# Scores of a linear attention built with all 128 keys stationary, merged into one matrix per chunk, with written-out loops

### Which function is being tuned?

```python
state = zeros(B, H, D, D)                       # B, H, S, D = 4, 8, 768, 48
for t in range(S):
    state = alpha[:, :, t, :, None] * state + einsum('bhd,bhe->bhde', k[:, :, t], v[:, :, t])
    y[:, :, t] = einsum('bhd,bhde->bhe', q[:, :, t], state)
x = y.transpose(0, 2, 1, 3).reshape(B * S, H * D)                 # 3072 x 384
h = x @ w_in;  x2 = (max(h, 0) + alpha_moe * min(h, 0)) @ w_out   # 384 -> 2048 -> 384
out = ((x2 @ w1) * (x2 @ w2) @ w3) @ w_out2                       # 384 -> 1024 -> 384
```

### Which lines change?

The stationary side of the scores becomes the 128 keys of a chunk, read from the loaded k, which is now decayed in place; the moving side stays the 64 queries of one level and side (two pieces for level 0). Each level's scores are copied under a mask into their place in one 128x128 matrix per chunk and head, and one product with V per chunk stands at the end of the pair. That makes 12 pieces a pair; masks go over 128x768 elements; ScalarE's copies of k and the loads of v_sets are gone. q, k, alpha, V, the products and the scores each have two buffers. All loops are written out.

```diff
...
-MASK_KINDS = LEVELS - 1
+MASK_KINDS = MASKED - 1
...
-        VSET_COLS = 2 * SETS * NC2 * HD
-        qka_sb = wc_raw[:, 0:3 * SEQ].rearrange("p (a b) -> p a b", a=3)
-        qw = even_x2_raw[:, 0:SEQ]
-
-        kw = [wc_raw[:, SEQ * (3 + n):SEQ * (4 + n)] for n in range(2)]
-        prod = even_x2_raw[:, SEQ:2 * SEQ]
-        vsets = wc_raw[:, 5 * SEQ:5 * SEQ + VSET_COLS]\
-            .rearrange("p (h a c d) -> p h a c d", h=2, a=SETS, c=NC2)
-        vs = sb("v_rows_sb", [P, 2, NC, HD], F32, ab_scope)
-
-
-        scores = [sb("scores_diagonal", [P, 2, 2 * NC2, HALF], F32, ab_scope)]
-        scores += [sb(f"scores{l}", [P, 2, NC2, HALF], F32, ab_scope) for l in range(1, LEVELS)]
+        QKA = 3 * SEQ
+        V_AT, V_COLS = 2 * QKA, 2 * NC * HD
+        qka_sb = [wc_raw[:, QKA * r:QKA * (r + 1)].rearrange("p (a b) -> p a b", a=3) for r in range(2)]
+        vs = [wc_raw[:, V_AT + V_COLS * r:V_AT + V_COLS * (r + 1)].rearrange("p (h c d) -> p h c d", h=2, c=NC)
+              for r in range(2)]
+        odd_work = sb("odd_pair_work", [P, 2 * SEQ], F32, ab_scope)
+        qw = [even_x2_raw[:, 0:SEQ], odd_work[:, 0:SEQ]]
+        prod = [even_x2_raw[:, SEQ:2 * SEQ], odd_work[:, SEQ:2 * SEQ]]
+        scores = [sb(f"scores{r}", [P, 2, NC, CHUNK], F32, ab_scope) for r in range(2)]
         ktr = sb("k_rows", [P, NC - 1, ROWS], F32, ab_scope)
-        state = sb("states", [P, NC - 1, HD], F32, ab_scope)
+        state = wc_raw[:, V_AT + 2 * V_COLS:V_AT + 2 * V_COLS + (NC - 1) * HD].rearrange("p (c d) -> p c d", c=NC - 1)
...
-        def score_sides(k):
-
-            return [(0, 0, 0, 0), (1, 0, 1, 1)] if k == 0 else [(0, k - 1, 0, 1)]
+        def score_columns(k):
+
+            return (0, k) if k < 2 else (k - 2, 1)
 
         def score_banks(k, two_sets):
 
             return sc_odd if two_sets and k % 2 == 1 else sc
 
...
         def qka_load(sp, p):
 
-            if due(LEVELS * (p - 1) + 1):
-                sp.wait_ge(s_qu, LEVELS * (p - 1) + 1)
-            if due(LEVELS * (p - 1) + 1):
-                sp.wait_ge(s_ku, LEVELS * (p - 1) + 1)
-            if due(LEVELS * (p - 1) + 1):
-                sp.wait_ge(s_pu, LEVELS * (p - 1) + 1)
-            if due(LEVELS * (p - 1) + 1):
-                sp.wait_ge(s_kr, LEVELS * (p - 1) + 1)
+            if due(2 * (p - 1)):
+                sp.wait_ge(s_tr, 2 * (p - 1))
             for h in range(2):
-                sp.dma_start(qka_sb[lane(h), :, :].rearrange("p a b -> p (a b)"),
-                             qka.rearrange("(n two) d x -> n two d x", two=2)[p, h]).then_inc(s_in, 16)
-
-        def vsets_load(sp, p):
-            if due(SCORES * p):
-                sp.wait_ge(s_pv, SCORES * p)
-            sp.dma_start(vsets[:, :, :, :, :].rearrange("p h a c d -> p (h a c d)"), vset[p]).then_inc(s_vset, 16)
+                sp.dma_start(qka_sb[p % 2][lane(h), :, :].rearrange("p a b -> p (a b)"),
+                             qka.rearrange("(n two) d x -> n two d x", two=2)[p, h]).then_inc(s_in[p % 2], 16)
 
         def vrows_load(sp, p):
-            if due(p):
-                sp.wait_ge(s_ktv, p)
-            sp.dma_start(vs[:, :, :, :].rearrange("p h c d -> p (h c d)"), vnat[p]).then_inc(s_vrow, 16)
+            if due(p - 1):
+                sp.wait_ge(s_pv, p - 1)
+            sp.dma_start(vs[p % 2][:, :, :, :].rearrange("p h c d -> p (h c d)"), vnat[p]).then_inc(s_vrow[p % 2], 16)
 
         def attention_sp_load(sp, p):
             qka_load(sp, p)
-            vsets_load(sp, p)
             vrows_load(sp, p)
...
         def attention_pe(pe, p, k, two_sets=False):
+            r = p % 2
             if k < SCORES:
-                l = k - 1
                 if k == 0:
-                    pe.wait_ge(s_in, 32 * (p + 1))
+                    pe.wait_ge(s_in[r], 32 * (p // 2 + 1))
                     if due(2 * p):
                         pe.wait_ge(s_kt, 2 * p)
                     if due((NC - 1) * p):
                         pe.wait_ge(s_st, (NC - 1) * p)
-                elif k == 1 or not two_sets:
+                elif not two_sets:
                     pe.wait_ge(s_mask, MASKED * p + k)
-                else:
+                elif due(MASKED * p + k - 1):
                     pe.wait_ge(s_mask, MASKED * p + k - 1)
-                if k == 1:
+                level, side = score_columns(k)
+                if k == 2:
                     pe.wait_ge(s_q0, p + 1)
-                if l >= 1:
-                    pe.wait_ge(s_qu, LEVELS * p + l)
-                    pe.wait_ge(s_ku, LEVELS * p + l)
-                    pe.wait_ge(s_kr, LEVELS * p + l)
-                through_gate(pe)
-                qq = qka_sb[:, 0, :] if k == 0 else qw[:, :]
-                for part, level, left, right in score_sides(k):
-                    for c2 in range(NC2):
-                        for par in range(2):
-                            for h in range(2):
-                                cols = chunk_cols(2 * c2 + par)
-                                if level == 0:
-                                    kk = halves(0, qka_sb[lane(h), 1, cols], left)
-                                else:
-                                    kk = kw[l % 2][lane(h), HALF * (2 * c2 + par):HALF * (2 * c2 + par + 1)]
-                                at = SLOT * part + HALF * c2
-                                mm = pe.matmul(score_banks(k, two_sets)[HALF * par:HALF * (par + 1), h, at:at + HALF],
-                                               kk, halves(level, qq[lane(h), cols], right), start=True, stop=True)
+                if level >= 1:
+                    pe.wait_ge(s_qu, LEVELS * p + level)
+                    pe.wait_ge(s_ku, LEVELS * p + level)
+                qq = qka_sb[r][:, 0, :] if k < 2 else qw[r]
+                for c in range(NC):
+                    for h in range(2):
+                        mm = pe.matmul(score_banks(k, two_sets)[:, h, HALF * c:HALF * (c + 1)],
+                                       qka_sb[r][lane(h), 1, chunk_cols(c)],
+                                       halves(level, qq[lane(h), chunk_cols(c)], side), start=True, stop=True)
                 mm.then_inc(s_rect, 1)
-            if 1 <= k <= SCORES:
-                j = k - 1
-                if j == 0:
-                    pe.wait_ge(s_vset, 16 * (p + 1))
-                    if due(2 * p):
-                        pe.wait_ge(s_yc, 2 * p)
-                if j < MASKED:
-                    pe.wait_ge(s_mask, MASKED * p + j + 1)
-                else:
-                    pe.wait_ge(s_scopy, p + 1)
-                through_gate(pe)
-                for part, level, left, right in score_sides(j):
-                    which = left if level == 0 else 1 + level
-                    for c2 in range(NC2):
-                        for n in range(2):
-                            for par in range(2):
-                                h = par ^ n
-                                steps = slice(HALF * par, HALF * (par + 1))
-
-                                mm = pe.matmul(halves(level, y_bank[par][lane(h), chunk_cols(c2)], right),
-                                               vsets[steps, h, which, c2, :],
-                                               score_tile(j)[steps, h, NC2 * part + c2, :],
-                                               start=(j == 0 and part == 0 and c2 == 0), stop=False,
-                                               skip_group_check=True)
-                mm.then_inc(s_pv, 1)
             if k == SCORES:
                 pe.wait_ge(s_ku, LEVELS * (p + 1))
-                pe.wait_ge(s_kr, LEVELS * (p + 1))
+                pe.wait_ge(s_scopy, p + 1)
                 for c in range(NC - 1):
-                    mm = pe.transpose(t_bank[c], kw[LEVELS % 2][0:ROWS, chunk_cols(c)], ident[0:ROWS, 0:ROWS])
+                    mm = pe.transpose(t_bank[c], qka_sb[r][0:ROWS, 1, chunk_cols(c)], ident[0:ROWS, 0:ROWS])
                     if c in (T_FIRST - 1, NC - 2):
                         mm.then_inc(s_tr, 1)
             if k == SCORES + 1:
                 pe.wait_ge(s_kt, 2 * (p + 1))
-                pe.wait_ge(s_vrow, 16 * (p + 1))
+                pe.wait_ge(s_vrow[r], 16 * (p // 2 + 1))
                 for c in range(NC - 1):
                     for h in range(2):
-                        mm = pe.matmul(u_bank[c][lane(h), :], ktr[:, c, lane(h)], vs[:, h, c, :],
+                        mm = pe.matmul(u_bank[c][lane(h), :], ktr[:, c, lane(h)], vs[r][:, h, c, :],
                                        start=True, stop=True)
                 mm.then_inc(s_ktv, 1)
             if k == SCORES + 2:
+                pe.wait_ge(s_mask, MASKED * (p + 1))
+                if due(2 * p):
+                    pe.wait_ge(s_yc, 2 * p)
+                for c in range(NC):
+                    for h in range(2):
+                        mm = pe.matmul(y_bank[c % 2][lane(h), chunk_cols(c // 2)], vs[r][:, h, c, :],
```

(196 more changed lines are left out.)

18 lines of the change are left out of this document (4 added, 14 removed).

### Where does the old version spend its time?

One profiled execution on the slowest core, in us unless ns is written; L12 is line 12 of the kernel. 1 busy time (PEld: TensorE's weight loads), 2 busy tenths in 40 slices (PEclk: granted clock), 3 DMA queues, 4 the chain that ended last, 5 costly groups with the idle time before them and its releaser, 6 DMA issues. The chain is left out here.

```text
span 1033.7 us, 29092 instructions
## 1 busy us (share of the span) xinstructions
PE 971.1 (94%) x11792; PEld 878.3 (85%) x11792; DVE 455.2 (44%) x796; ACT 282.2 (27%) x585; POOL 318.7 (31%) x363
## 2 busy tenths in 40 slices
PE   3878979999999989999999999999899999999998
PEld 2545568888888878888888899998899999999997
DVE  2545655555555545636546544343432223222321
ACT  1333332232222222222222222211332322322322
POOL 4324435445445525635544533232000000000000
PEclk9889889999999989999999999999899999999999
DMA  7656542332333222321422222010110110110000
GB/s 253 185 146 188 154 137 93 94 71 72 87 87 94 50 94 64 95 99 37 128 74 57 88 91 96 1 46 5 65 42 6 47 46 1 47 46 0 23 23 23
DMA packets 25803, 78.94 MB, mean 76 GB/s; under 512 B 3296, under 2 KB 12640, under 8 KB 21984
## 3 DMA queue, kind: packets, MB, share of 16 engines
q1 hardware_dynamic: 25696, 77.32, 25.6%
HBM read 62.56 MB, written 14.16 MB: 74 GB/s over the span
## 5 line engine op out<-in xcount | busy, mean ns | idle before, releaser
L831 POOL TENSOR_TENSOR g_lo<-g,g_hi 128x384 fp32r<-128x384 f32 x128 | 142.7, 1118 | 175.3 <-ACT g_hi L859 175.3
L811 DVE TENSOR_SCALAR g<-bank,alpha_sb 128x384 f32<-128x384 f32 x128 | 79.1, 618 | 212.1 <-PE bank L684 211.8
L859 ACT CAST g_hi<-g 128x384 fp32r<-128x384 f32 x128 | 65.7, 514 | 363.6 <-DVE g L813 363.6
L682 PE MATMUL bank<-x_hi,wb_hi 128*128 128x384 f32 x384 | 139.0, 362 | 13.6 <-issue 8.5
L461 POOL TENSOR_TENSOR wc_raw<-wc_raw,even_x_raw 128x384 f32<-128x384 f32 x96 | 103.1, 1074 | 153.5 <-PE score_banks L322 126.0
L684 PE MATMUL bank<-x_hi,wb_lo 128*128 128x384 f32 x384 | 131.6, 343 | 0.0
L683 PE MATMUL bank<-x_lo,wb_hi 128*128 128x384 f32 x384 | 131.1, 341 | 0.0
L996 DVE TENSOR_TENSOR ab<-a_sb,bank 128x384 f32<-128x384 f32 x64 | 35.5, 555 | 175.7 <-ACT a_sb L1041 175.7
L682 PE MATMUL more_score_banks<-g_hi,wb_hi 128*128 128x384 f32 x256 | 94.0, 367 | 1.3 <-issue 0.5
L682 PEld LDWEIGHTS bank<-x_hi,wb_hi 128*128 128x128 f32 x384 | 73.5, 191 | 21.9 <-issue 10.8
L683 PE MATMUL more_score_banks<-g_lo,wb_hi 128*128 128x384 f32 x256 | 85.9, 336 | 0.0
(11 more groups left out here) (93 smaller groups left out, 1903.8 us busy)
## 6 DMA issues: line engine op xcount, KB each, us to landing
wc_raw<-v_sets SPq DMA_DIRECT2D x16, 1152.0 KB, 5.7
wc_raw<-qka SPq DMA_DIRECT2D x32, 432.0 KB, 6.0
wb_stage<-wb SPq DMA_DIRECT2D x24, 256.0 KB, 3.9
v_rows_sb<-v_rows SPq DMA_DIRECT2D x16, 288.0 KB, 3.8
attention_out<-y_sb SPq DMA_DIRECT2D x32, 144.0 KB, 2.3
first_mlp_out<-x_out SPq DMA_DIRECT2D x8, 576.0 KB, 3.9
w_sb<-w3t SPq DMA_DIRECT2D x8, 512.0 KB, 8.4
out<-out_sb SPq DMA_DIRECT2D x7, 576.0 KB, 3.3
```

What stands on the lines that cost most here:

```text
L682: pe.matmul(o, w[0], x[0], start=first, stop=False)
L811: dve.tensor_scalar(t, h, 0.0, alpha_sb[:, f:f + 1], ALU.min, ALU.mult).then_inc(s_neg, 1)
L831: pool.tensor_tensor(g_lo[f % G_RING][:, :], g[f % 2][:, :], g_hi[f % G_RING][:, :].bitcast(F32), ALU.subtract).then_inc(s_glo, 1)
L859: act.copy(g_hi[f % G_RING][:, :], g[f % 2][:, :]).then_inc(s_ghi, 1)
```

### How long did it take before?

| what | before |
|---|---|
| time, median of 3 runs | 1031.13 us |
| span of the profiled execution | 1033.7 us |
| TensorE matmul busy | 971.1 us (94%), 11792 instructions |
| VectorE busy | 455.2 us (44%) |
| GpSimd busy | 318.7 us (31%) |
| ScalarE busy | 282.2 us (27%) |
| 40 to 140 us (stage A): TensorE, VectorE, GpSimd busy | 81.5, 52.8, 37.0 us |
| 330 to 420 us (stage B): TensorE, VectorE, GpSimd busy | 86.9, 47.3, 44.6 us |
| DMA, 40 to 90 us | 0.61 of 16 engines, 185 GB/s |
| DMA, 330 to 420 us | 0.32, 92 GB/s |
| HBM read, written | 62.56 MB, 14.16 MB |
| loads of v_sets | 16 of 1152 KB |

### What was predicted before the run?

The prediction took TensorE to bound the kernel where attention runs beside the first MLP. From 1031 us it added 8 for TensorE work, 8 for stalls, -8 loops, -4 first stage and +1 memsets: 1036 us, range 1008 to 1056.

### Did it help?

The edit cost 13.8% of the run time.

The changed kernel takes 1172.44 us (median of 4 runs, 1171.53 to 1180.08) against 1032.34 us for the kernel before (4 runs, 1029.01 to 1033.71): ratio 1.138, 95% interval 1.134 to 1.141. It is 140 us slower, far outside the predicted range.

A forecast was written before the change was run, and what follows sets the result against it.

The forecast's parts named there:

- TensorE bounds the kernel beside the MLP: Where attention runs beside the first MLP, TensorE was taken as the bound, busy 86 of 90 us.
- The price of a piece with 128 keys: Scores beside the first MLP: 0.75 us a piece instead of 0.40, nine times, about +3.1 us a pair.
- a row of 20 instructions at 29 ns: The only two-tile row, 48 columns in 0.58 us, taken to suggest about 31 ns an instruction with 64 columns.
- One product with V in place of nine: Product with V: one block of 24 instructions, estimated 1.4 us, replaces 9 x 0.45, -2.6 us a pair.
- The doubled masks: VectorE masks over 768 columns take 1.03 us instead of 0.59, stalling TensorE about 0.2 us a piece: +8 us.
- The loops: Back edges of the MLP loop: the four waits for issue, 8.5 us, go, -8 us.
- The first stage: Before the first MLP: the pieces' chain grows, but v_sets is not loaded and loads run a pair ahead, -4 us.

### Why was the prediction wrong?

The main cause of the 140 us: the scores' stationary tiles of 128 keys. An instruction with such a tile took 58, 62 and 72 ns with 32, 64 and 128 columns streaming, so its price goes by the loaded columns and little by what streams, where 48x64 tiles in four quadrants cost 17 to 18 ns each. A piece of scores took 1.48 us in place of 0.40. With the keys split back into tiles of 64 and all else of the change kept, a piece took 0.86 us and the kernel 1088.5 us in place of 1172.4: 84 of the 140 us.

Point by point:

- That TensorE bounds the kernel beside the MLP was right. With tiles of 64 keys 56 us of TensorE's work were taken off the ten pairs of tiles 1 to 7, and these fell by 47 us, while TensorE's waits for VectorE beside the MLP rose from about 25 to about 38 us.
- The price of a piece with 128 keys is the step that failed. The prediction argued that only two tiles can overlap and took about 31 ns an instruction from a row of 20 instructions at 29 ns: +0.35 us a piece. It measured 62 ns, +1.08 us a piece, three times as much. The row it leaned on had 128 partitions and only 48 stationary columns, and its two tiles lay in different halves of the output partitions; it said how streams overlap, not what a load of 128 columns costs. With twice as many loads under the same streams a piece took 2.80 us, with half as many 0.86 us: the loads set the time. The sum counted columns that stream and never columns that are loaded. Nor was that row the only one with two tiles. The kernel before also multiplies q with the state in two tiles of 48x48:

```profile
332.65 1.30 PE L371 MATMUL bank<-even_x_raw,states 48*48 48x128 f32 x20
333.88 0.44 PE L682 MATMUL more_score_banks<-g_hi,wb_hi 128*128 128x384 f32 x1
```

- This row gives 61 ns an instruction with 48 columns loaded and 128 streaming. Beside the 29 ns with 48 streaming it shows streams setting the price where the load is small; neither row has a load larger than its stream, as the changed scores have.
- The Trainium skill, TensorE: Matmul & The Clock Gate, section "LDWEIGHTS (loading the stationary operand)", says that a load's time goes by its columns and not by its rows. The runs agree: an instruction took 58 ns with 48 partitions and 128 columns loaded and 32 streaming, and 29 ns with 128 partitions and 48 columns loaded and 48 streaming. By the formula of that section of the Trainium skill, columns / 1.2 in ns, 128 columns make an estimated 107 ns. The runs show 58 to 62 ns an instruction at the higher clock level and 115 ns at the lower (24 instructions from 81.31 to 84.06 us of the changed kernel, granted clock 0.50). The Trainium skill, TensorEngine Tiling (Array Packing), section "Key Properties", says that different tiles can execute their loads and matmuls in parallel. The traces agree for 48x64 tiles in quadrants (17 ns for a load of 64 columns and its stream). For two 48x128 tiles no run shows it: 62 ns an instruction can be one load after another at about 60 ns, or two side by side at about 120. The transposes of k, which load 128 columns over 112 partitions and cannot lie side by side, follow each other every 82 ns and speak for the first, if their loads cost the same.
- One product with V in place of nine: predicted 1.4 us a pair, measured 1.45. Right.
- The doubled masks: the mechanism was right, the size not. Predicted 1.03 us a mask and 8 us of stalls; the mean is 1.45, because the four masks of a pair that write single elements or pairs with gaps take 1.9. TensorE waited 23.6 us for masks and the q updates behind them beside the MLP. Halving the masks brought 21 us with tiles of 128 keys and 39 us with tiles of 64; in tiles 1 to 7 alone it brought 28 and 27 us.
- The loops: predicted -8 us, from four waits for issue. Written out in the kernel before alone, they brought no difference that can be measured (ratio 0.998, 0.9955 to 1.0007): 16 us less in tiles 1 to 7 and 8 us more before them. In that first part TensorE stood still three times in the middle of a block of products, 13.0 us in all, where the kernel with loops did so once, for 5.4 us. The changed kernel has no such wait there.
- The first stage: predicted -4 us, since the loads run ahead, and without a price for the dearer pieces. The loads did get out of the way, yet the first MLP starts at 178.2 us in place of 137.2. Where tiles of 64 keys were put back it started at 151.1 us, so the tile shape accounts for 27 of these 41 us. How much of that came through the granted clock was not isolated: from 40 to 190 us it was 0.73 to 0.80 in the changed kernel, 0.83 to 0.93 with tiles of 64, 0.86 to 0.95 before. With the masks halved as well it started at 145.6 us, and in the kernel before with its loops written out at 145.1.

The account of the 140 us, by differences of whole runs: from the kernel before to the same with its loops written out -2 to -4 (1028.4; within the noise), from there to the changed kernel with 64-key tiles and halved masks +21 (1049.3), full masks +39 (1088.5), 128-key tiles +84 (1172.4). In the other order the masks come to 21 (1172.4 to 1151.2) and the tile shape to 102 (1151.2 to 1049.3), so the split holds for its order; the tile shape is the larger in both. The times with tiles of 64 keys or with halved masks are of single runs, and the kernel before varied from 1027.7 to 1032.3 us beside the groups of runs. The 21 fit the added work on TensorE, about 1.8 us a pair: all 128 keys, in tiles of whatever shape, are twice the products of the old kernel, which took only the keys to the left of a level's queries. That work was not tried alone. What caused the lower clock in stage A was not isolated.

### What carries over to other kernels?

Before a small matmul is widened, price both sides of the instruction: the columns that stream and the columns that are loaded. Where few columns stream, a load of 128 can be nearly the whole price (58 ns with 32 streaming, 72 with 128), and fewer, fuller instructions are then slower than many small ones in quadrants. Take the price from a row with the same stationary shape; if there is none, widen the range.

When several partial results are merged into one strided matrix, the copy that merges them grows with the full width and with the gaps it writes into; on an engine that feeds the next piece this turns into waits. Read the waits together with what stands behind the copy on that engine: here the update after it was what released TensorE.

### What did the runs show of the hardware?

- An fp32 matmul instruction with a 48x128 stationary tile took 58, 62 and 72 ns with 32, 64 and 128 streaming columns (two heads alternating in partitions 0 to 47 and 64 to 111); with 48x64 tiles in four quadrants and 64 columns it took 17 to 18 ns. At the lower clock level (granted 0.50) the 48x128 tile with 64 columns took 115 ns.
- A masked copy over 128x768 on VectorE took 1.0 us where it wrote runs of four elements and more and 1.9 us where it wrote single elements or pairs with gaps.
- Five transposes that load 128 columns over 112 partitions and stream 112 took 0.41 us, 82 ns each, at a granted clock of 1.00.
- The granted clock was 0.81 beside the MLP in the run where loads of 128 columns stood before streams of only 32, with TensorE busy 198 of 200 us; in the changed kernel it was 0.98.
